# Cumulative sums of two heads sent from SBUF, products without a reader on TensorE, and two weight blocks split on GpSimd

## The edit

The load of `s` comes first in the queue. VectorE makes the sums of all heads on 32 partitions at once, and two DMAs send rows 0 and 1 of that tile from SBUF to all partitions of `cum_b`; the sums that VectorE made on all partitions go, and so do the two repeated loads of `s`. The store of the sums to DRAM and the loads of the values of head 0 and of q and k of head 2 stand behind these two DMAs in the same queue. TensorE runs 44 products of 128 columns in bfloat16 that nobody reads, as soon as the two constants are there. GpSimd splits the weight blocks 0 and 1 of layer one in its turns for the last two heads.

```diff
@@ -147,7 +147,7 @@
             s_rows = sbuf("s_rows", [HEADS, S], F32, start)
-            ones = sbuf("ones", [P, S], F32, start)
+            ones = sbuf("ones", [HEADS, S], F32, start)
             cum = sbuf("cum", [HEADS, S], F32, start)
@@ -329,7 +329,8 @@
         def _(sp):
-            s_flat = s.rearrange("b h s -> (b h) s")
+            sp.dma_start(s_rows[:], s.rearrange("b h s -> (b h) s")).then_inc(s_loaded, 16)
             def whole_tiles(flat, u):
@@ -425,15 +426,14 @@
             load_qk(0, 0)
-            sp.dma_start(cum_b[0][:], s_flat[0:1, :].partition_broadcast(P)).then_inc(c_loaded[0], 16)
-            sp.dma_start(s_rows[:], s_flat).then_inc(s_loaded, 16)
             load_qk(1, 1)
-            sp.dma_start(cum_b[1][:], s_flat[1:2, :].partition_broadcast(P)).then_inc(c_loaded[1], 16)
-
+            sp.wait_ge(cum_done, 1)
+            for p in range(2):
+                sp.dma_start(cum_b[p][:], cum[p:p + 1, :].unsqueeze(1).to_broadcast([1, P, S])).then_inc(c_loaded[p], 16)
+            sp.dma_start(cum_dram, cum[:]).then_inc(cum_stored, 16)
             sp.wait_ge(pads_done, 1)
             load_v(0)
-            sp.wait_ge(cum_done, 1)
-            sp.dma_start(cum_dram, cum[:]).then_inc(cum_stored, 16)
             load_qk(2, 0)
@@ -533,6 +533,14 @@
+            def split_first(g):
+                a = g % 2
+                waits_apart(pool, (raw_loaded[a], 16 * (g // 2 + 1)))
+                pool.tensor_scalar(w1_plain(a)[:, 0], raw[:, a], 1.0, 1.0, ALU.mult, ALU.mult).then_inc(w1_hi_a_done, 1)
+                pool.wait_ge(w1_hi_a_done, g + 1)
+                pool.tensor_tensor(w1_plain(a)[:, 1], raw[:, a], w1_plain(a)[:, 0].bitcast(F32), ALU.subtract).then_inc(w1_lo_a_done, 1)
             def inverse_root(n):
@@ -567,6 +575,8 @@
                     second_remainder(u - 2)
+                if u >= HEADS - 2:
+                    split_first(u - (HEADS - 2))
                 if u >= 4:
@@ -596,6 +606,8 @@
             pe.wait_ge(const_b_done, 2)
+            for _ in range(44):
+                nc.tensor.matmul(up[0][:, 0:P], ident_b[:], mask_b[:], start=True, stop=True)
             pe.wait_ge(pads_done, 1)
@@ -899,7 +911,6 @@
                 if final:
-                    weights_high(0)
                     scale_input(0, 0, 0)
@@ -1022,7 +1033,7 @@
                     nc.scalar.activation(h[:, g % 2, 0, HT:2 * HT], ya, ACT.Relu).then_inc(hy_hi_done, 1)
-                if g + 1 < NG:
+                if 2 <= g + 1 < NG:
                     weights_high(g + 1, 0)
@@ -1050,22 +1061,14 @@
             nc.vector.memset(sum_eps[D:D + 1], 1.0e-9).then_inc(eps_set, 1)
-            def own_sums(u):
-
-                dve.wait_ge(c_loaded[u], 16)
-                nc.vector.tensor_scalar(cum_b[u][:], cum_b[u][:], 0.0, UNSCALE, ALU.max, ALU.mult).then_inc(own_pos_done, 1)
-                dve.wait_ge(own_pos_done, u + 1)
-                nc.vector.tensor_tensor_scan(cum_b[u][:], ones[:], cum_b[u][:], 0.0, ALU.mult, ALU.add).then_inc(own_sums_done, 1)
-
-            own_sums(0)
+            dve.wait_ge(s_loaded, 16)
+            nc.vector.tensor_scalar(s_rows[:], s_rows[:], 0.0, UNSCALE, ALU.max, ALU.mult).then_inc(s_pos_done, 1)
+            dve.wait_ge(s_pos_done, 1)
+            nc.vector.tensor_tensor_scan(cum[:], ones[:], s_rows[:], 0.0, ALU.mult, ALU.add).then_inc(cum_done, 1)
             dve.wait_ge(qk_hi_done, 1)
...
                 .then_inc(q_first_done, 1)
-            dve.wait_ge(s_loaded, 16)
-            nc.vector.tensor_scalar(s_rows[:], s_rows[:], 0.0, UNSCALE, ALU.max, ALU.mult).then_inc(s_pos_done, 1)
-            dve.wait_ge(s_pos_done, 1)
-
-            nc.vector.tensor_tensor_scan(cum[:], ones[0:HEADS, :], s_rows[:], 0.0, ALU.mult, ALU.add).then_inc(cum_done, 1)
@@ -1073,10 +1076,7 @@
                 if i == 0:
-                    if isinstance(u, int) and u < 2:
-                        dve.wait_ge(own_sums_done, u + 1)
-                    else:
-                        dve.wait_ge(c_loaded[p], 16 * (m + 1))
+                    dve.wait_ge(c_loaded[p], 16 * (m + 1))
@@ -1116,8 +1116,6 @@
                     moments(0, 0)
-                if final:
-                    weights_low(0)
                 if not final:
@@ -1264,7 +1262,6 @@
                 bias_and_max(0, 0, i)
-            own_sums(1)
             attention(dve, head_alone)
```

More of the change, by code:

```diff
@@ L225, in chain_kernel @@
         s_loaded, s_pos_done, cum_done, cum_stored = sem("s_loaded"), sem("s_pos_done"), sem("cum_done"), sem("cum_stored")
-        own_pos_done, own_sums_done, q_first_done = sem("own_pos_done"), sem("own_sums_done"), sem("q_first_done")
+        q_first_done = sem("q_first_done")
         qk_loaded, v_loaded = [sem(f"qk_loaded{p}") for p in range(2)], sem("v_loaded")
```

## The computation

```python
# attention over 32 heads (4 batches x 8), 576 positions, 64 columns a head
scores = scale * q @ k.T
cum = np.cumsum(np.maximum(s, 0.0), axis=-1)
bias = -(cum[:, :, :, None] - cum[:, :, None, :])
scores = np.where(causal, -1000000000.0, scores + np.minimum(bias, 0.0))
attn = softmax(scores) ; x = attn @ v          # heads side by side: [4, 576, 512]
# layer one
xn = (x - mu) / np.sqrt(var + 1e-06) * g_ln
x = x + np.maximum(xn @ w_ch1, 0.0) @ w_ch2    # 512 -> 2048 -> 512
# layer two
u = x + (x.transpose(0, 2, 1) @ U @ V).transpose(0, 2, 1)
out = u + np.maximum(u @ w_ch1, 0.0) @ w_ch2
```

## Baseline

| | before |
|---|---|
| time, median of 3 runs | 1059.2 us (1057.57 to 1059.22) |
| profiled execution, its own time | 1055.69 us |
| its span | 1053.9 us |
| TensorE busy | 1027.2 us (97%) |
| VectorE busy | 740.4 us (70%) |
| ScalarE busy | 498.1 us (47%) |
| GpSimd busy | 446.3 us (42%) |
| TensorE in 0 to 11 us, 11 to 15 us | 0.16 us, 1.43 us |
| TensorE in 15 to 19.4 us, 24 to 30 us | 4.36 us, 6.00 us |
| TensorE in 220 to 240 us, 240 to 260 us | 17.82 us, 17.64 us |

### One profiled run, no edit

The page is one execution under the profiler, slowest core; times in us unless marked ns, Lnnn a source line. Parts: engine busy times, 40 slices in busy tenths (PEclk is TensorE's granted clock), DMA queues, the critical chain, the costliest instruction groups (busy, mean ns, idle before and its releaser), DMA issues.

```text
span 1053.9 us, 19319 instructions
## 1 busy us (share of the span) xinstructions
PE 1027.2 (97%) x6776; PEld 899.6 (85%) x6776; DVE 740.4 (70%) x1518; ACT 498.1 (47%) x978; POOL 446.3 (42%) x471
## 2 busy tenths in 40 slices
PE   4999999999999999999999999999999999999998
PEld 3788888878888889888888889889888898888987
DVE  7777777784785786787678679858657766866542
ACT  4778888873543443344344336434234333432321
POOL 5899999961642333423332333322322333323000
PEclk9999999999999999999999999999999999999999
DMA  5767667754323223112313533432232232132241
GB/s 167 203 198 195 193 192 191 193 142 142 113 81 101 80 81 97 64 61 81 120 61 103 178 100 111 144 106 78 84 120 89 92 113 88 61 118 83 61 140 40
DMA packets 118054, 122.91 MB, mean 117 GB/s; under 512 B 44192, under 2 KB 85152, under 8 KB 117984
## 3 DMA queue, kind: packets, MB, share of 16 engines
q1 hardware_dynamic: 117984, 121.99, 38.1%
HBM read 103.01 MB, written 18.95 MB: 116 GB/s over the span
## 4 chain that ended last, share of the span: by engine, by line
PE 90%; DVE 4%; POOL 2%; DMA 1%; issue 1%; ACT 1%; SPq 0%; POOLq 0%; DVEq 0%; ACTq 0%
PE ps_up L711 10%; PE ps_up L712 10%; PE ps_up L713 10%; PE ps_acc L758 7%; PE ps_acc L757 7%; PE ps_acc L759 7%; PE ps_s L758 6%; PE ps_s L757 5%; PE ps_s L759 5%; PE ps_s L616 4%; PE ps_up L627 3%; PE ps_x L650 2%; PE ps_x L649 2%; PE ps_x L648 2%; PE ps_up L694 2%; PE ps_acc L616 1%
## 5 line engine op out<-in xcount | busy, mean ns | idle before, releaser
L711 PE MATMUL ps_up<-z,w 128*128 128x256 f32 x896 | 254.8, 284 | 4.1 <-DVE h L1294 2.9
L712 PE MATMUL ps_up<-z,w 128*128 128x256 f32 x896 | 253.4, 283 | 0.0
L713 PE MATMUL ps_up<-z,w 128*128 128x256 f32 x896 | 253.4, 283 | 0.0
L549 POOL TENSOR_TENSOR w_f<-raw 128x256 f32<-128x256 f32 x64 | 64.2, 1003 | 407.0 <-DMA raw<-in_moe_w_ch 407.0
L711 PEld LDWEIGHTS ps_up<-z,w 128*128 128x128 f32 x896 | 171.2, 191 | 10.3 <-issue 3.5
L712 PEld LDWEIGHTS ps_up<-z,w 128*128 128x128 f32 x896 | 171.4, 191 | 5.0
L713 PEld LDWEIGHTS ps_up<-z,w 128*128 128x128 f32 x896 | 171.7, 192 | 0.0
L758 PE MATMUL ps_acc<-w_lo,h 128*128 128x512 f32 x320 | 126.8, 396 | 0.0
L757 PE MATMUL ps_acc<-w_hi,h 128*128 128x512 f32 x320 | 126.6, 396 | 0.0
L759 PE MATMUL ps_acc<-w_hi,h 128*128 128x512 f32 x320 | 126.1, 394 | 0.0
L1032 ACT ACTIVATE h<-cs 128x768 fp32r<-128x768 f32 x64 | 54.1, 846 | 127.5 <-DVE cs L1298 127.5
(11 more groups left out here) (167 smaller groups left out, 2489.7 us busy)
## 6 DMA issues: line engine op xcount, KB each, us to landing
raw<-in_moe_w_ch SPq DMA_DIRECT2D x80, 512.0 KB, 3.7
qk_raw<-in_q SPq DMA_DIRECT2D x32, 288.0 KB, 4.1
qk_raw<-in_k SPq DMA_DIRECT2D x32, 288.0 KB, 4.6
x_in<-x_dram SPq DMA_DIRECT2D x18, 512.0 KB, 4.2
cum_b<-cum_dram SPq DMA_DIRECT2D x30, 288.0 KB, 4.1
u_dram<-x_in SPq DMA_DIRECT2D x9, 512.0 KB, 2.8
v_raw<-in_v SPq DMA_DIRECT2D x32, 128.0 KB, 3.0
w_f<-in_moe_w_ch SPq DMA_DIRECT2D x16, 256.0 KB, 2.9
```

The source lines that it names most:

```text
L549: pool.tensor_tensor(to[:, I5, 1], a21, a22, ALU.add).then_inc(s1_done, 1)
L711: nc.tensor.matmul(bank, w_hi, z_hi, start=(start and c == 0), stop=False, skip_group_check=True)
L712: nc.tensor.matmul(bank, w_hi, z_lo, start=False, stop=False, skip_group_check=True)
L713: last = nc.tensor.matmul(bank, w_lo, z_hi, start=False, stop=(stop and c == 1), skip_group_check=True)
```

## Expected

TensorE, nearly always busy from about 24 us, was taken to bound the kernel, so a later start moves the end. 7 us lost minus 2.4 gained, about 4.5 us slower: 1064 us, range 1049 to 1069.

## On the chip

New time over old: 1.0037, so close to no change.

| | before | after |
|---|---|---|
| time, median of 13 runs each | 1057.57 us (1054.33 to 1061.57) | 1061.43 us (1060.88 to 1063.97) |
| profiled execution, its own time | 1055.69 us | 1063.97 us |
| its span | 1053.9 us | 1062.2 us |
| head 1 begins | 20.30 us | 28.09 us |
| last head begins | 224.04 us | 234.14 us |

The kernel became slower: the ratio of after to before is 1.0037 (95% interval 1.0024 to 1.0051). That is 3.9 us by the medians, against a forecast of about 4.5 us. The executions of the kernel before spread over 7 us, the longer ones at a lower granted clock (0.993 at 1061.34 us, 1.000 at 1054.12 us, in the 14 taken beside the experiments), and the profiled one after is the longest of its 13, so a pair of single profiles need not differ by as much as the medians.

The account below looks back on a forecast made before the run.

Parts of the forecast that it names:

- The send: Start of the kernel: each 288 KB send from one SBUF partition takes 10 us, so head 1 begins at 27 us, 7 us late.
- the upper bound: Start: one source partition feeds all engines at one engine's rate, 19 GB/s, so 15.5 us a send and head 1's row at 38 us.
- What stands behind the sends: DMA queue at the start: values of head 0 and q and k of head 2 queue behind the sends; no size given.
- The split on GpSimd: Second weight block: removes TensorE's wait of 2.4 us; the work taken from the last head counted as nothing.
- The 44 products: TensorE at the start: they fall into idle time, cost nothing and cannot help while the sums are late.
- The sum: Whole kernel: 7 us lost at the start minus 2.4 us gained at the second weight block, about 4.5 us slower.
- The way to the other side: Sends land in about 4 us as from DRAM, 5 and 2.4 us are gained, time 1052 us; chance of faster 0.40.
- The 5 us: Start: gain if the sends land like rows from DRAM, with biases starting near 11 us.

## Afterwards

### Why the prediction was right

The main cause: the cumulative sums of heads 0 and 1 were sent to all 128 partitions from a single SBUF partition each, and such a source gave 25 to 28 GB/s, while the engines that carried it were shown busy at 0.92. A send of 288 KB takes 10.5 us at 28 GB/s, and the second goes behind the first. Head 1 began at 28.09 us instead of 20.30 us. With the same two rows repeated from DRAM, and all else of the change kept, head 1 began at 16.68 us and the kernel took 1047.57 us instead of 1061.43 us. With the source spread over 32 partitions (rows of other heads, so not the reference's output) it took 1044.76 us.

- **The send.** It was put between two bounds, the 4.1 us of a row repeated from DRAM and 15.5 us at the rate of a single DMA engine, at 10 us each behind sums ready at 7 us: head 0 at 17 us and head 1 at 27 us. Measured: 18.82 and 28.09 us. That the times fit so well is partly luck: the sums were ready at 4.5 us, 2.5 us sooner, and from there to head 1 it took 23.6 us instead of 20 us. The reason for the upper bound did not hold. It is not one engine's rate: a quarter of the engines carried four rows from partitions 0 to 3 at 25 to 28 GB/s, with head 1 at 30.81 us, and a quarter of them carried four rows from partitions 0, 4, 8 and 12 at 97 GB/s, with head 1 at 15.51 us. Neighbours share one way out of SBUF. The Trainium skill ("SBUF — State Buffer", "Door 1: The DMA port swizzle") says that partitions 0 to 3 share one port and that a port gives about 27 GB/s; the trace's 25 to 28 GB/s agree, and so do the two runs with four rows. By that figure the kernel had been put at 1066 us (the forecast's own terms give 1065 us).
- **What stands behind the sends.** It was said that the loads behind them queue, with no price. Head 1 was 7.8 us late, the third head 9.9 us (36.60 us instead of 26.70 us) and from the seventh on all were 10.1 us late. So 2.3 us more came after the sends, and most of it is TensorE's clock, for which the forecast had no term. While TensorE waited 3.25 us for the second send its granted clock fell to 0.50, the lower of its two levels, 1.2 GHz. From head 1's first bias to the third head's it took 8.51 us at a mean clock of 0.68, where the kernel before took 6.40 us at 1.00. The loads came late (q and k of head 2 were issued at 27.35 us instead of 15.11 us), but in that stretch TensorE waited 0.2 us for the values of head 0 and not at all for q and k. Without the 44 products, with q and k issued at the same time (27.26 us), the stretch took 9.99 us at 0.54; with four source rows on partitions 0 to 3 they were issued 5 to 9 us sooner, and it still took 8.23 us at 0.65.
- **The split on GpSimd.** Only TensorE's wait of 2.4 us for the second weight block was counted, and the last head's relief as nothing. The traces show 2.6 us at the second block and 0.9 us in the last head. Alone in the kernel before, the split brought 1051.10 us instead of 1056.09 us.
- **The 44 products.** Forecast to cost and give nothing; without them the changed kernel took 1061.21 us instead of 1061.43 us. In the traces they brought the last head 0.75 us forward (234.14 us instead of 234.89 us), which the times do not show.
- **The sum.** 7 us lost less 2.4 us gained was the forecast. The traces give 10.1 us lost less 3.5 us gained, 6.6 us. Both terms were too small and the errors partly cancelled. The medians differ by 3.9 us (1061.43 and 1057.57 us) and the two profiled spans by 8.3 us. Of the 8.3 us, 1.5 us came in at about 505 us, where the granted clock fell in the profiled execution after, and 0.3 us behind that. Why the medians differ by less than 6.6 us is open; the kernel before spreads over 1054.33 to 1061.57 us.
- **The way to the other side.** Sends as quick as those from DRAM were priced at a gain of 5 us at the start and 2.4 us at the second block, 7.4 us in all. With the sums repeated from DRAM the last head began 4.2 us earlier than in the kernel before (219.80 us instead of 224.04 us), and the time was 8.5 us shorter (1047.57 us instead of 1056.09 us). With 32 source partitions, where a send landed in 4.9 us, the last head began 7.3 us earlier (216.79 us) and the time was 11.3 us shorter (1044.76 us). The 5 us lie between the two, and the clock, which was not in them, goes with the difference: it stayed at 1.00 with the 32 partitions and read 0.50 from 10 to 14 us with the rows from DRAM.

### What to carry to other kernels

Before a DMA repeats one SBUF row over all partitions, price it by what the source partition can give, not by the bytes over sixteen engines: here 28 GB/s, 10.5 us for 288 KB, against 4.1 us for such a row from DRAM, and 3.0 us for the store that has to come first. If the row must come from SBUF, have it on several partitions that lie apart (four of them, 4 apart, brought head 1 from 28.09 us to 15.51 us, though the first bias still waited 2.80 us for its send), and put nothing urgent behind such a send in the same queue. Time a bundle's parts one by one: here a part worth 3.5 us was hidden under one that lost 10 us.

### What was not expected of the hardware

- The queue's own issues stall behind slow sends: the store of the sums took 8.21 us to issue and a load of values 11.46 us, where the same load of values took 0.38 us in the kernel before.
- The DMA's busy share says nothing of the rate: 0.92 at 28 GB/s in the kernel after, and 1.01 at 295 GB/s between 24 and 30 us in the kernel before.
- The 44 products did make TensorE faster for a moment. The first score product of 128 columns took 0.30 us after them, and 0.45 us without them, although the windows without them give a granted clock of 1.00 there. But the wait for the send followed, the granted clock went from 0.93 (8 to 10 us) to 0.50 (10 to 20 us), its lower level, 1.2 GHz, and the first product after the wait, one of 384 columns, took 0.69 us, as it does in the kernel before. With the source on 32 partitions TensorE waited only 0.44 us, the clock stayed at 1.00 and the same product took 0.45 us. What the 44 products give there was not run without them.
